# Linear attention ahead of two routed MoE layers: q laid out turned, k and v with 128 tokens of a head on the partitions, and half of k'v between the first tiles

**Profiler page.** One profiled execution on the slowest core, in us unless ns is written; L12 is line 12 of the kernel. 1 busy time (PEld: TensorE's weight loads), 2 busy tenths in 40 slices (PEclk: granted clock), 3 DMA queues, 4 the chain that ended last, 5 costly groups with the idle time before them and its releaser, 6 DMA issues.

```text
span 559.9 us, 10201 instructions
## 1 busy us (share of the span) xinstructions
PE 526.5 (94%) x3900; PEld 472.8 (84%) x3901; DVE 334.7 (60%) x760; ACT 286.0 (51%) x633; POOL 165.4 (30%) x165
## 2 busy tenths in 40 slices
PE   7699888999999999999979999999999999999993
PEld 7687678899999999999867879898887979798982
DVE  0015999778688688788685666356362736556420
ACT  1019863377577577668531565355343635455421
POOL 6002561541633633643503103130401313030101
PEclk9799999899999999999999999999999999999997
DMA  8996332696766775851013994644646164410000
GB/s 260 393 410 261 140 150 65 207 391 240 256 226 220 243 251 202 297 202 41 33 13 97 400 331 124 239 154 170 209 130 230 56 227 155 169 55 29 14 20 15
DMA packets 46869, 102.50 MB, mean 183 GB/s; under 512 B 11579, under 2 KB 11579, under 8 KB 46816
## 3 DMA queue, kind: packets, MB, share of 16 engines
q1 hardware_dynamic: 39328, 86.24, 43.2%
q0 software_dynamic: 5600, 15.48, 8.5%
q10 hardware_dynamic: 1888, 0.07, 0.2%
HBM read 89.77 MB, written 13.59 MB: 185 GB/s over the span
## 4 chain that ended last, share of the span: by engine, by line
PE 80%; DVE 8%; DMA 5%; issue 3%; ACT 1%; POOL 1%; SPq 0%; DVEq 0%; POOLq 0%
PE bank L1311 10%; PE bank L1329 7%; PE bank L1377 6%; PE bank L1378 6%; PE bank L1379 6%; PE bank L1315 6%; PE bank L1316 6%; PE bank L1317 6%; PE bank L1292 5%; PE bank L1313 4%; PE bank L1346 3%; PE bank L1331 3%; PE bank L1195 3%; DMA vin<-in_v 3%; DMA rows<-x_dram,rows_of 3%
## 5 line engine op out<-in xcount | busy, mean ns | idle before, releaser
L1068 DVE TENSOR_TENSOR w2l<-w2raw,w2h 128x512 fp32r<-128x512 f32 x128 | 88.3, 690 | 31.1 <-ACT w2h L702 29.5
L1311 PE MATMUL bank<-xt,w1h 128*128 128x384 f32 (+5 forms) x320 | 88.9, 358 | 0.0
L1313 PE MATMUL bank<-xt,w1l 128*128 128x192 f32 (+5 forms) x320 | 78.5, 245 | 0.0
L702 ACT CAST w2h<-w2raw 128x512 fp32r<-128x512 f32 x128 | 78.1, 613 | 0.0
L560 POOL DMA_INDIRECT out_rows<-yrow,rows_of x23 | 24.5, 1067 | 178.4 <-ACT yrow L765 178.4
L1315 PE MATMUL bank<-xt,w1h 128*128 128x384 f32 (+6 forms) x224 | 69.3, 309 | 1.2 <-issue 1.2
L1329 PE MATMUL bank<-hx,w2h 128*128 128x384 f32 (+5 forms) x256 | 69.3, 353 | 0.1
L1316 PE MATMUL bank<-xt,w1h 128*128 128x384 f32 (+6 forms) x224 | 69.2, 309 | 0.0
L1317 PE MATMUL bank<-xt,w1l 128*128 128x384 f32 (+6 forms) x224 | 69.1, 308 | 0.0
L688 ACT CAST w1h<-w1raw 128x1024 fp32r<-128x1024 f32 x64 | 64.8, 1053 | 0.0
L529 POOL TENSOR_TENSOR w1l<-w1raw,w1h 128x1024 fp32r<-128x1024 f32 x16 | 38.9, 2452 | 83.5 <-ACT w1h L688 83.5
(11 more groups left out here) (179 smaller groups left out, 960.3 us busy)
## 6 DMA issues: line engine op xcount, KB each, us to landing
w1raw<-in_moe_w SPq DMA_DIRECT2D x16, 2048.0 KB, 9.0
w2raw<-in_moe_w SPq DMA_DIRECT2D x16, 2048.0 KB, 9.7
x_dram<-xa SPq DMA_DIRECT2D x6, 792.0 KB, 3.3
qin<-in_q SPq DMA_DIRECT2D x4, 1152.0 KB, 14.6
kin<-in_k SPq DMA_DIRECT2D x3, 1152.0 KB, 17.9
vin<-in_v SPq DMA_DIRECT2D x3, 1152.0 KB, 18.6
kin<-in_k SPq DMA_DIRECT2D x2, 576.0 KB, 5.7
vin<-in_v SPq DMA_DIRECT2D x2, 576.0 KB, 6.8
```

The costliest lines, as they stand in the source:

```text
L702: A.copy(w2h[:, f, :], w2raw[g % 2][:, f, :]).then_inc(w2_hi, 1)
L1068: V.tensor_tensor(w2l[:, f, :], w2raw[g % 2][:, f, :], w2h[:, f, :].bitcast(F32), ALU.subtract)\
L1311: T.matmul(hidden[:, 0:2 * n].rearrange("p (s n) -> p s n", s=2), w1h[:, c, cols], xt[:, :, c, 0:n], start=(c == 0), stop=False)
L1313: last = T.matmul(ps, w1l[:, c, cols], xth[:, c, 0:n], start=False, stop=(c == KC - 1))
```

**Old kernel.**

- time, median of 3 runs: 564.97 us
- the profiled execution's own time, its span: 561.58 us, 559.9 us
- PE busy: 526.5 us (94%)
- DVE busy: 334.7 us (60%)
- ACT busy: 286.0 us (51%)
- POOL busy: 165.4 us (30%)
- HBM read, written: 89.77 MB, 13.59 MB

**Reference program.**

```python
kv = np.einsum('bhsd,bhse->bhde', k, v)
out = np.einsum('bhsd,bhde->bhse', q, kv)
rms = np.sqrt(np.mean(out * out, axis=-1, keepdims=True) + 1e-06)
x = (out / rms * g_norm)          # then (batch, token, head*dim) rows, 2304 x 512
x = moe(x, ...)                   # skip score, gate, expert = argmax, relu(x w1) w2
return moe2(x, ...)               # gate, expert = argmax, capacity, relu(x w1) w2
```

**Change tried.** The host hands q, k and v over in another order of elements. q comes with head size (of a pair) on the partitions and tokens behind it, so the tiles of q are used as they land: the copies `query_rows`, the transposes and the copies `queries` are gone. k and v come with 128 tokens of one head on the partitions (four such chunks, and a last one of 64 tokens of either head), so k'v of a pair takes 5 steps of two products in place of 9. The loads are issued in the order k, v of batches 0 and 1, q of the first two batches (in two pieces, 3 tiles and 6), k, v of batches 2 and 3, the rest of q. k'v of batches 2 and 3 is made between the first tiles: the products behind tiles 2 and 5, the transposes behind 3 and 6, the gate columns behind 4 and 7. Small filling products (`keep_warm`) stand before batch 1 (24) and behind the other tiles (3 each). The clearing of the fourth `kvx` moves to the start, and some buffers move.

```diff
+        MADE, TURNED, GATED = (2, J - 4), (3, J - 3), (4, J - 2)
+        FIRST = J // 3
...
             load_kv(0, slice(PAIRS // 2, PAIRS), kv_in[0])
-            for b in range(1, NB):
+            load_kv(1, slice(0, PAIRS), kv_in[1])
+            load_q(0)
+            for b in range(2, NB):
                 load_kv(b, slice(0, PAIRS), kv_in[b])
-            for u in range(2):
-                load_q(u)
+            load_q(1)
...
-            for b in range(NB):
+            for b in range(2):
                 kv_low(b)
                 kv_turned(b)
-            query_rows(0)
-            query_rows(1)
-            queries(0)
-            query_rows(2)
-            queries(1)
-            query_rows(3)
             for t in range(NT):
                 squares(t)
-                if t + 2 < NT:
-                    queries(t + 2)
-                if t + 4 < NT:
-                    query_rows(t + 4)
+                if t in MADE:
+                    kv_low(MADE.index(t) + 2)
+                if t in TURNED:
+                    kv_turned(TURNED.index(t) + 2)
                 roots(t)
...
-            for b in range(NB):
+            for b in range(2):
                 kv_high(b)
                 gate_columns(b)
             for t in range(NT):
                 sums(t)
+                if t in MADE:
+                    kv_high(MADE.index(t) + 2)
+                if t in GATED:
+                    gate_columns(GATED.index(t) + 2)
                 if t >= 1:
                     norm(t - 1)
...
                 for m in pairs:
-                    for j in range(J):
+                    for c in range(full + 1):
                         for a in range(2):
                             half = slice(a * HD, (a + 1) * HD)
-                            last = T.matmul(kv_ps[b % 2][a][half, m * HD:(m + 1) * HD],
-                                            kin[b][half, m, j * HD:(j + 1) * HD],
-                                            vin[b][half, m, j * HD:(j + 1) * HD], start=(j == 0), stop=(j == J - 1))
+                            tokens, j = (slice(0, P), a * full + c) if c < full else (half, J - 1)
+                            last = T.matmul(kv_ps[b][a][half, m * HD:(m + 1) * HD],
+                                            kin[b][tokens, m, j * HD:(j + 1) * HD],
+                                            vin[b][tokens, m, j * HD:(j + 1) * HD], start=(c == 0), stop=(c == full))
...
-            keep_warm(qt_ps[0], 20)
+            keep_warm(bank[4], 20)
             keys_values(0, low)
             keys_values(0, high_pairs)
-            for b in range(NB):
-                if b + 1 < NB:
-                    keys_values(b + 1, low)
-                turn_kv(b)
-                if b + 1 < NB:
-                    keys_values(b + 1, high_pairs)
-                gate_columns(b)
-            queries(0)
-            queries(1)
+            turn_kv(0)
+            gate_columns(0)
+            keep_warm(bank[5], 24)
+            keys_values(1, range(PAIRS))
+            turn_kv(1)
+            gate_columns(1)
             for t in range(NT):
                 outputs(t)
-                if t + 2 < NT:
-                    queries(t + 2)
+                for b in range(2, NB):
+                    if t == MADE[b - 2]:
+                        keys_values(b, range(PAIRS))
+                    if t == TURNED[b - 2]:
+                        turn_kv(b)
+                    if t == GATED[b - 2]:
+                        gate_columns(b)
+                if t not in (*MADE, *TURNED, *GATED) and t + 1 < NT:
+                    keep_warm(bank[4], 3)
```

More of the change, by code:

```diff
@@ L17, with build @@
 BLOCK = 192
-def build(nc, q, k, v, g_norm, w_skip, w_gate, w1, w2, w_gate2, w1b, w2b, out):
-    NB, NH, SEQ, HD = q.shape
+def build(nc, shape, q, k, v, g_norm, w_skip, w_gate, w1, w2, w_gate2, w1b, w2b, out):
+    NB, NH, SEQ, HD = shape
     D = NH * HD
@@ L172, in build @@
     KVW = P + GC
-    place_kvx = [6 * KV + b * PAIRS * KVW * 4 for b in range(3)] + [2 * D * 4]
+    place_kvx = [6 * KV + b * PAIRS * KVW * 4 for b in range(3)] + [SM]
     kvx = [at(f"kvx{b}", place_kvx[b], [P, PAIRS, KVW]) for b in range(NB)]
[L175 to L179, removed]
+    assert 6 * KV + 3 * PAIRS * KVW * 4 <= 4 * W and KV <= min(W, 2 * ROWS)
+    qin = [at(f"qin{u}", R0 + u * NH * XD * 4, [P, J, PAIRS, P]) for u in range(2)]
+    glt = at("glt", 2 * KV, [P, NT, NH, GH])
     xa = at("xa", XA, [P, NT, XW])
@@ L183, in build @@
     assert KV + 3 * D * 4 <= SM - R1
-    qt = [at(f"qt{u}", SM + u * D * 4, [P, PAIRS, P]) for u in range(3)]
-    ATT = SM + 3 * D * 4
+    ATT = SM + PAIRS * KVW * 4
     ms = at("ms", ATT, [P, NT, NH])
     rstd = at("rstd", ATT + NT * NH * 4, [P, NT, NH])
-    assert XA + NT * XW * 4 <= R0 and ATT + 2 * NT * NH * 4 <= PS and 4 * KV >= 2 * W and 4 * KV + NT * NH * GH * 4 <= 3 * W
+    assert XA + NT * XW * 4 <= R0 and ATT + 2 * NT * NH * 4 <= PS and NT * NH * GH * 4 <= 2 * KV
     ov_w1, ov_w2 = at("ov_w1", 6 * W, [P, KC, F]), at("ov_w2", 7 * W, [P, FC, D])
@@ L262, in build @@
         o_ps = [psum[:, n * 512:(n + 2) * 512].rearrange("p (m c) -> p m c", m=PAIRS) for n in (0, 2, 6)]
-        qt_ps = bank[4:6]
-        kv_ps = [bank[0:2], bank[2:4]]
-        kvt_ps, mg_ps = bank[4:6], [bank[6 + u][:, 0:PAIRS * GC] for u in range(2)]
+        kv_ps = [bank[0:2], bank[2:4], [bank[4]] * 2, [bank[5]] * 2]
+        kvt_ps, mg_ps = [bank[4], bank[5], bank[5], bank[4]], [bank[n][:, 0:PAIRS * GC] for n in (6, 7, 4, 5)]
         offs_ps, cnt_ps = SMALL[:, 0:2 * SETS], HID[2][:, 0:SETS]
@@ L278, in build @@
         consts, params = sem("consts"), sem("params")
-        kv_in, q_in = [sem(f"kv_in{b}") for b in range(NB)], two("q_in")
+        kv_in, q_in = [sem(f"kv_in{b}") for b in range(NB)], [two("q_in0_"), two("q_in1_")]
         kv_first = sem("kv_first")
@@ L282, in build @@
         mg_done, mg_sb, gw_sb = sem("mg_done"), sem("mg_sb"), sem("gw_sb")
-        qr_sb, qt_done, qt_sb = sem("qr_sb"), sem("qt_done"), sem("qt_sb")
         o_done, sq_done, summed, rooted, o_free = (sem(n) for n in ("o_done", "sq_done", "summed", "rooted", "o_free"))
@@ L289, in build @@
         tab_done, placed, weighted, w_out = sem("tab_done"), sem("placed"), sem("weighted"), sem("w_out")
-        cleared = sem("cleared")
         turn_sb, gslot_sb = sem("turn_sb"), sem("gslot_sb")
@@ L386, in load_kv @@
                 for tile, t in ((kin[b], k), (vin[b], v)):
-                    rows = t[b].rearrange("h s d -> (h s d)").rearrange("(m p x) -> p m x", m=PAIRS, p=P)
-                    sp.dma_start(tile[:, pairs, :], rows[:, pairs, :]).then_inc(landed, 16)
+                    sp.dma_start(tile[:, pairs, :], t[b][:, pairs, :]).then_inc(landed, 16)
             def load_q(u):
-                for a in range(2):
-                    sp.dma_start(qin[u][a::2, :, :], q[2 * u + a].rearrange("h (p j) d -> p h (j d)", j=J))\
-                        .then_inc(q_in[u], 16)
+                for n, tiles in enumerate((slice(0, FIRST), slice(FIRST, J))):
+                    sp.dma_start(qin[u][:, tiles, :, :], q[u][:, tiles, :, :]).then_inc(q_in[u][n], 16)
             def weights(L, t, e, split):
@@ L481, in _ @@
             G.memset(ones[:], 1.0).then_inc(consts, 1)
-            for b in range(3):
+            for b in range(NB):
                 G.memset(kvx[b][:], 0.0)
@@ L516, in _ @@
                     in_=xa[:, NT - 1, :], in_offset=None, bounds_check=N - 1, oob_is_err=False).then_inc(ov_out, 16)
-            pool.wait_ge(kv_done, 1)
-            G.memset(kvx[3][:], 0.0).then_inc(cleared, 1)
             pool.wait_ge(params, 16 * 6)
@@ L627, in kv_low @@
                 act.wait_ge(kv_done, b + 1)
-                if b == 3:
-                    act.wait_ge(cleared, 1)
-                A.copy(kvx[b][0:HD, :, 0:HD], kv_ps[b % 2][0][0:HD, 0:PAIRS * HD].rearrange("p (m c) -> p m c", m=PAIRS))\
+                A.copy(kvx[b][0:HD, :, 0:HD], kv_ps[b][0][0:HD, 0:PAIRS * HD].rearrange("p (m c) -> p m c", m=PAIRS))\
                     .then_inc(kvx_sb, 1)
@@ L636, in kv_turned @@
                     act.wait_ge(mg_done, b)
[L637 to L653, removed]
+                A.copy(kvt[:], kvt_ps[b]).then_inc(kvt_sb, 1)
             def squares(t):
@@ L835, in kv_high @@
                 dve.wait_ge(kv_done, b + 1)
-                if b == 3:
-                    dve.wait_ge(cleared, 1)
                 V.tensor_copy(kvx[b][HD:P, :, HD:P],
-                              kv_ps[b % 2][1][HD:P, 0:PAIRS * HD].rearrange("p (m c) -> p m c", m=PAIRS))\
+                              kv_ps[b][1][HD:P, 0:PAIRS * HD].rearrange("p (m c) -> p m c", m=PAIRS))\
                     .then_inc(kvx_sb, 1)
@@ L843, in gate_columns @@
                 dve.wait_ge(mg_done, b + 1)
-                V.tensor_copy(kvx[b][:, :, P:KVW], mg_ps[b % 2].rearrange("p (m c) -> p m c", m=PAIRS)).then_inc(mg_sb, 1)
```

(63 more changed lines are left out.)

**Predicted.** The prediction took VectorE to bound the attention tiles, at about 41.2 us for 18. Tiles starting 19 us sooner, less 6 us added in the loop, gave a 13 us gain: 552 us, range 545 to 558 us.

**After the run.** The edit cost 2.2% of the run time.

The changed kernel took 577.11 us (median of 4 runs, 573.11 to 581.49) against 565.65 us for the kernel before in the same comparison (4 runs, 563.59 to 573.26): a ratio of 1.0217, 95% interval 1.0119 to 1.0314. It is slower, by 1.2 to 3.1% on this interval, where 552 us was forecast. Repeated later, the changed kernel took 565.56 to 577.72 us in ten runs, median 572.80, beside 563.86 us (13 runs, 561.40 to 569.21) for the kernel before. The interval given for that repetition, 1.0053 (0.9998 to 1.0107), leaves out runs over 1.5% above the fastest of the same kernel, here five of the ten, and whether those are a slower state of the chip or this kernel's own spread is not known. The medians of all runs are 572.80 / 563.86 = 1.016 apart. So the size of the loss is not settled, from 0.5 to 2.2%; the forecast gain is absent in both comparisons.

What follows compares the result with a forecast made beforehand.

Steps and rivals of the forecast that it cites:

- v of batch 1 at 19.3 us, q 2 us later, first tile at about 26 us: Head of the attention: after these landings and batch 1's k'v, copies, transposes and gate columns, tiles start 19 us sooner.
- k and v of batches 2 and 3 land by 29 and 35 us: Loads during the tile loop: at about 400 GB/s these arrive ahead of tiles 2 and 5, which come before their k'v.
- VectorE sets the pace: The 18 attention tiles: VectorE, busy 9.25 of 10 us, limits them at 2.3 us a tile, about 41.2 us in all.
- the loop takes 47 us: The 18 attention tiles with k'v of batches 2 and 3 inserted: 47 us, ending near 73 us.
- the 6 us forecast: Tile loop: extra VectorE copies and waits for inserted products and gate columns cost about 3 us a batch, 6 in all.
- The gain goes through to the end: Behind the attention: nothing overlaps it, so the 13 us gained there shortens the whole kernel, to 552 us.
- the 13 us forecast: Whole kernel: gain from tiles starting 19 us sooner, less 6 us of added work and waits in the loop.
- The way to slower that was named: Tile loop: TensorE idles without transposes, its clock falls to half, tiles cost 3.2 us, total 569 us; slower given 0.04.

**Why the prediction was wrong.**

**Main cause.** The large loads of k and v, now in runs of 9216 bytes per partition and not 2304, held back six small parameter loads (gate weights, skip weights and g) that go to the same DMA engines as 1888 small packets. VectorE needs the parameters for the first thing in its list, so its first copy of k'v waited for them until 24.3 us (31.8 us in another run), and the 18 tiles behind it started at 44.0 us (51.6 us), against 45.1 us in the kernel before and 26 us forecast. With k and v cut into runs of 2304 bytes again, and the rest of the change kept, the parameters were there at 14.2 us, the first tile started at 30.0 us and the kernel took 553.9 us, 0.981 of the kernel before. With the long runs kept and the parameters put into one load of 144 packets, issued first, the first tile started at 30.3 us and the kernel took 553.0 us, 0.978. With the long runs alone put into the kernel before, its parameters came at 29.7 us in place of 16.4 and its first tile 8.5 us later.

**"v of batch 1 at 19.3 us, q 2 us later, first tile at about 26 us".** This is the step that failed: the forecast start of the tiles, summed from the landing of v and q and the work on batch 1. It counted what the products wait for and left out what the copies of the products wait for. VectorE's list in the kernel before already waits 16.3 us for the parameters. That wait was hidden, because TensorE's next work, k'v of batch 1, waited for its data until 19.3 us; and it was left out of the sum, though the change lengthens the packets that the parameters have to pass. The landing of v itself was no worse than forecast (issued at 4.2 us, 13.3 us to landing, so about 17.5 us). The first tile came 18 us later than forecast: the parameters ended at 24.3 us, where k'v of batch 0 had been ready for its copy at about 13.6, and 24 filling products behind them, which the sum did not hold either, took 8.1 us, most of it at 1.2 GHz after TensorE had stood still for 11.8 us. With the parameters early the fillers took 5.4 us (short runs) and 7.1 us (one load), and the first tile was still 4 us later than forecast; with short runs and without the 24 fillers it started at 28.5 us. The forecast that k and v of batches 2 and 3 land by 29 and 35 us leaves out the 2 us of q's first piece, which makes 31 and 37 by its own rate; no wait hung on it.

**"VectorE sets the pace", "the loop takes 47 us".** The number was right: from the first tile to the last logit sums it took 92.46 - 44.04 = 48.4 us, and 48.5 us with the short runs. Of the 7.2 us above the 41.2 before, VectorE's extra copies are 1.6 us (busy 36.4 us in the loop, 34.8 before) and its waits for the inserted k'v 3.8 us, near the 6 us forecast. That VectorE sets the pace did not hold. TensorE, with the inserted k'v and the small fillers behind the other tiles, was busy 48.1 of the 48.4 us, and the chain of waits runs through it for about 34.6 us of them, against about 12.3 of 41.2 us before. How long the loop is without the small fillers was not tried, so that the number fits is in part luck. Taking two copies a tile from ScalarE (8.75 to 4.01 us busy of 10) made no shorter loop.

**"The gain goes through to the end".** The rule held, with the sign turned. The first product of the experts' stage starts 6.2 us later than before (112.2 against 106.1 us) and 7.0 us sooner (99.1 us) with the short runs. From there to the end it took 453.8 us before, 453.0 with the short runs, 459.2 in the changed kernel's first profile and 456.2 in its second. So of the 11.5 us between the profiles of the kernel before and the changed kernel (559.9 and 571.4 us), 6.2 us lie ahead of the experts and 5.4 us behind their start. Those ahead are the late parameters: they cost 13.1 us against the short runs (112.2 - 99.1) and with that more than the 7.0 us gained. Those behind are not explained. They stand at the passage to the second layer: from the last turning products of the first layer (273.28 us before, 279.75 after) to the same product of the second (330.05 and 341.58) it takes 56.8 us before and 61.8 after. The granted clock there (PEclk, the third value from the end of each line) reads 0.98 before and 0.88 in the changed kernel's first profile, the lines being in that order:

```profile
270.00:340.00 70.00, 62.94 (x372) 55.41 (x371) 47.04 (x140) 30.09 (x75) 15.14 (x15) 0.98 0.54 187
270.00:340.00 70.00, 65.33 (x368) 57.07 (x366) 44.99 (x137) 28.21 (x70) 17.27 (x14) 0.88 0.45 153
```

It is 0.93 to 0.98 in the other runs. The change alters no work in that stretch, and the amount differs from run to run; its cause stays open.

**The size.** With the one wait out of the way the kernel takes 553 to 554 us, the forecast 552 us within its range. So a gain was there, hidden whole by a term that the sum did not hold. It is smaller than the 13 us forecast: with the short runs the attention ends at 78.5 us, where 73 us was forecast and 86.3 us was measured before, a gain of 7.8 us, and the medians lie 10 to 11 us under those of the kernel before beside them. That 553 to 554 us comes so near to 552 is in part luck.

**The way to slower that was named** (TensorE idle in the tiles, its clock down) was the wrong one: with the small fillers TensorE is not idle there, and the clock reads 1.00 from 50 to 100 us. It fell ahead of the tiles, to 0.50 from 20 to 30 us, while TensorE waited behind the parameters.

The Trainium skill's page "DMA: Bandwidth & Descriptors", section "Queues, rings and completion order", says that a DMA engine takes turns between the queues that have work for it, a whole packet at a time. These traces agree in the direction: the wait goes with the length of the other queue's packets and, as far as that can be told apart from an earlier issue, with the number of its own. As an estimate, with each run taken as one packet, strict turns would give 118 packets for each of 16 engines (1888 / 16), each behind 2304 bytes at 25 GB/s (about 400 / 16): 10.9 us, beside 13.4 us measured with short runs from the first of the six issues to the last landing. With runs of 9216 bytes it would be 43 us, where 23.5 to 31.0 us were measured (the first batch's runs are 4608 bytes), so turns of one run for one are not what these runs show for long runs.

**What to carry to other kernels.**

A layout that makes a large load's runs longer also changes when small loads beside it land: look for everything that waits on small, many-packet loads, also where that wait is hidden today, before work is moved up to meet it. Pack constants into one load of few packets and issue it first; here that took the changed kernel from 572.80 to 552.95 us in one comparison, a gain of 2.2% on the kernel before, and the slowest run with it (554.22 us) lies under the fastest without (565.56 us). Whether issuing the six loads ahead of the bulk would do alone was not tried. When the start of a stage is forecast, follow every list that feeds it, the copies out of PSUM as well as the products and their data.

**What was not expected of the hardware.**

- Four times longer runs of k and v, at much the same rate (397 GB/s from 20 to 30 us with short runs, 410 to 425 with long ones), delayed the last of the parameter loads (0.07 MB in all) from 10.3 us to 20.3, 27.4 and 27.8 us from issue to landing, with the same order of loads. The spread is as notable as the delay.
- k'v of a batch in 40 products, 32 of them of 128 tokens, takes 3.36 us at the full clock (80 records, behind tiles 2 and 5); in 72 products of 64 tokens it took 4.48 us (twice 2.24 us for 72 records). Fewer by 1.8 times, faster by only 1.3 times.
